# The expert with most tokens of the first eight groups goes first, and two of its tiles run while the last group is routed

**Profile.** One profiled execution on the slowest core, in us unless ns is written; L12 is line 12 of the kernel. 1 busy time (PEld: TensorE's weight loads), 2 busy tenths in 40 slices (PEclk: granted clock), 3 DMA queues, 4 the chain that ended last, 5 costly groups with the idle time before them and its releaser, 6 DMA issues.

```text
span 930.6 us, 21732 instructions
## 1 busy us (share of the span) xinstructions
PE 884.8 (95%) x8176; PEld 795.8 (86%) x8177; DVE 370.1 (40%) x817; ACT 265.4 (29%) x484; POOL 162.0 (17%) x228
## 2 busy tenths in 40 slices
PE   9899999999999999999999999999489999999994
PEld 6888999989899898999989899897378888788883
DVE  5677894214223231322314223235573233624431
ACT  4564543212121222212212121125142222413311
POOL 6774203300000000000000000000123331432321
PEclk9999999999999999999999999999699999999998
DMA  9995733110000100000010000005421114315110
GB/s 243 253 239 170 234 119 107 60 46 2 12 34 0 45 0 23 23 11 34 0 43 2 11 34 0 23 1 204 142 85 56 45 35 149 120 38 206 41 35 18
DMA packets 62032, 68.47 MB, mean 74 GB/s; under 512 B 30238, under 2 KB 46750, under 8 KB 61984
## 3 DMA queue, kind: packets, MB, share of 16 engines
q1 hardware_dynamic: 55280, 45.20, 16.0%
q0 software_dynamic: 6560, 22.56, 7.9%
q10 hardware_dynamic: 144, 0.01, 0.0%
HBM read 54.11 MB, written 14.69 MB: 74 GB/s over the span
## 4 chain that ended last, share of the span: by engine, by line
PE 90%; DMA 3%; issue 2%; DVE 2%; ACT 1%; POOLq 0%; POOL 0%; SPq 0%; ACTq 0%; DVEq 0%
PE bank L1089 34%; PE bank L1110 16%; PE bank L1232 11%; PE bank L1213 9%; PE bank L981 4%; PE bank L1058 4%; PE bank L1005 4%; PE bank L1225 2%; DMA xg<-y_rows,row_in 2%; PE bank L1126 2%; PE bank L1041 1%; PE bank L1119 1%; PE bank L1196 1%; DMA out<-o_sb,row_out 1%; DMA k_sb<-kT 1%
## 5 line engine op out<-in xcount | busy, mean ns | idle before, releaser
L762 DVE TENSOR_TENSOR prod<-silu,bank 128x256 f32<-128x256 f32 x108 | 45.5, 421 | 251.6 <-ACT silu L552 251.6
L1089 PE MATMUL bank<-x_hi,wg_hi 128*128 128x256 f32 x432 | 125.3, 290 | 0.0
L1089 PE MATMUL bank<-x_hi,wv_hi 128*128 128x256 f32 x432 | 122.3, 283 | 0.0
L1089 PE MATMUL bank<-x_lo,wv_hi 128*128 128x256 f32 x432 | 122.3, 283 | 0.0
L1089 PE MATMUL bank<-x_hi,wv_lo 128*128 128x256 f32 x432 | 122.2, 283 | 0.0
L1089 PE MATMUL bank<-x_hi,wg_lo 128*128 128x256 f32 x432 | 122.2, 283 | 0.0
L1089 PE MATMUL bank<-x_lo,wg_hi 128*128 128x256 f32 x432 | 122.1, 283 | 0.0
L552 ACT ACTIVATE silu<-bank 128x256 f32<-128x256 f32 x108 | 41.5, 384 | 253.0 <-PE bank L1089 253.0
L1110 PE MATMUL bank<-wo_hi,h_hi 128*128 128x512 f32 x216 | 85.8, 397 | 0.0
L1110 PE MATMUL bank<-wo_hi,h_lo 128*128 128x512 f32 x216 | 84.3, 390 | 0.0
L1110 PE MATMUL bank<-wo_lo,h_hi 128*128 128x512 f32 x216 | 84.2, 390 | 0.0
(11 more groups left out here) (192 smaller groups left out, 1602.4 us busy)
## 6 DMA issues: line engine op xcount, KB each, us to landing
e_w<-w SPq DMA_DIRECT2D x32, 512.0 KB, 5.5
stage<-w_out POOLq DMA_DIRECT2D x16, 384.0 KB, 4.1
x_in<-x_rows SPq DMA_DIRECT2D x9, 512.0 KB, 3.6
y_rows<-y_sb SPq DMA_DIRECT2D x18, 256.0 KB, 2.0
k_sb<-kT SPq DMA_DIRECT2D x16, 256.0 KB, 5.4
v_sb<-v SPq DMA_DIRECT2D x16, 256.0 KB, 5.5
q_sb<-qT SPq DMA_DIRECT2D x16, 256.0 KB, 3.3
x_rows<-x_sb SPq DMA_DIRECT2D x16, 256.0 KB, 3.4
```

The source lines that it names most:

```text
L762: dve.tensor_tensor(prod[:, c % 2, :], silu[:, c % 2, :], bank[2 + c % 2][:, 0:GT], ALU.mult).then_inc(prod_ready, 1)
L1089: mm = pe.matmul(acc[:, 0:GT], w[:, k, cols], x[:, k, :], start=(k == 0 and i == 0), stop=(k == KC - 1 and i == 2))
```

**Timings so far.**

| | before |
|---|---|
| median of 3 runs | 933.75 us (932.15 to 936.49) |
| the profiled execution | 932.3 us, span 930.6 us |
| TensorE busy | 884.8 us (95%) |
| VectorE, ScalarE, GpSimd busy | 370.1, 265.4, 162.0 us |
| mean granted TensorE clock | 0.986 |
| chain that ended last | TensorE 90%, DMA 3%, issue 2%, VectorE 2% |

**Computes.**

```python
x = attention(q, k, v, w_phi)                     # (2304, 512)
g = x @ w_gate; silu = g / (1 + np.exp(-g))       # 512 -> 1536
y = (silu * (x @ w_val)) @ w_out                  # (2304, 512)
logits = y @ w_router                             # (2304, 8)
e_idx = np.argmax(logits, axis=1)
probs = softmax(logits)
gate_w = probs[np.arange(N), e_idx]
eom = 1.0 / (1.0 + np.exp(-(y @ w_output_gate)))
for e in range(8):
    mask = e_idx == e
    h = np.maximum(y[mask] @ w1[e], 0.0)          # 512 -> 1024
    out[mask] = gate_w[mask, None] * eom[mask, e, None] * (h @ w2[e])
```

**Change tried.** Which expert is first is now decided in the middle of the last group's hidden layer: the one that has most tokens of groups 0 to 7. Its first two lists of 128 tokens (all of groups 0 to 7) are read from `places` before the last group is in them. They are gathered once the last hidden layer is done, and the two tiles' matmuls stand in TensorE's program between the steps of the last group's routing; VectorE and ScalarE have their parts between the steps of routing and tables. The scales of tokens of the first 16 tiles are computed and stored first (`scale_early`), those of all of them later. The loop over tiles starts at tile 2. The second layer accumulates in bank 7 and no longer in bank 4. The cores of the diff, engine by engine:

```diff
+            def early_gather(t):
+                pool.indirect_dma_start(xg[:], None, y_rows[0:EARLY * P, :],
+                                        bass.IndirectOffsetOnAxis(ap=early_rows[:, t:t + 1], axis=0),
+                                        bounds_check=EARLY * P - 1, oob_is_err=False).then_inc(xg_in, 16)
+
+            def scale_lookup(rows, n, at):
+                pool.indirect_dma_start(scale_in[:], None, rows, bass.IndirectOffsetOnAxis(ap=at, axis=0),
+                                        bounds_check=n - 1, oob_is_err=False).then_inc(sc_in, 16)
+
+            def scatter(t, rows):
+                pool.wait_ge(o_ready, alone(pool, t + 2))
+                pool.indirect_dma_start(out, bass.IndirectOffsetOnAxis(ap=rows, axis=0), o_sb[:], None,
+                                        bounds_check=NT - 1, oob_is_err=False).then_inc(o_out, 16)
+
+            pool.wait_ge(gv_done, NG * FC)
+            pool.wait_ge(early_ready, 1)
+            for t in range(TT):
+                pool.wait_ge(y_out[t], 16 * NG)
+            early_gather(0)
+            pool.wait_ge(early_at_ready, 1)
+            pool.wait_ge(scale_out, 16)
+            scale_lookup(scale_early, EARLY * P, early_at[:, 0:1])
+            pool.wait_ge(xt_done, 1)
+            early_gather(1)
+            scatter(0, early_rows[:, 0:1])
+
+
+            pool.wait_ge(rows_ready, 1)
             for t in range(TT):
                 pool.wait_ge(y_out[t], 16 * NG + 16)
-            pool.memset(xg[:], 0.0).then_inc(consts, 1)
-            pool.memset(scale_in[:], 0.0).then_inc(consts, 1)
-            pool.wait_ge(consts, 8)
-            pool.wait_ge(rows_ready, 1)
 
...
+            def exps(c0, c1, groups):
+                act.wait_ge(g_rows, 2 * groups)
+                act.activation(r_e[:, c0:c1], r_d[:, c0:c1], ACT.Exp).then_inc(r_act, 1)
+                act.activation(r_s[:, c0:c1], r_z[:, c0:c1], ACT.Exp, scale=-1.0).then_inc(r_act, 1)
+
+            def store_scales(rows, cols, n):
+                act.wait_ge(scale_ready, n)
+                act.dma_start(rows.rearrange("(p t) o -> p (t o)", p=P), r_scale[:, 0:cols]).then_inc(scale_out, 16)
+
+            def rows_high(t):
+                act.wait_ge(xt_done, t + 1)
+                act.activation(xgT_hi[:], bank[2][:], ACT.Copy).then_inc(xthi_ready, 1)
+
             hidden(NG - 1)
+            exps(0, EARLY, NG - 1)
             for c in range(CH):
                 e_high(c // HALF, c, c % HALF)
                 if c == HALF - 1:
                     y_copy(NG - 1, 0)
+                    rows_high(0)
+            store_scales(scale_early, EARLY, 1)
             y_copy(NG - 1, 1)
 
-
-
-            act.wait_ge(g_rows, 2 * NG)
-            act.activation(r_e[:], r_d[:], ACT.Exp).then_inc(r_act, 1)
-            act.activation(r_s[:], r_z[:], ACT.Exp, scale=-1.0).then_inc(r_act, 1)
-
-
-            def rows_high(t):
-                act.wait_ge(xt_done, t + 1)
-                act.activation(xgT_hi[:], bank[2][:], ACT.Copy).then_inc(xthi_ready, 1)
-
-            act.wait_ge(y_done, NG * TT)
-            act.wait_ge(y_out[0], 16 * NG + 16)
-            act.wait_ge(y_out[1], 16 * NG + 16)
-            rows_high(0)
-            act.wait_ge(scale_ready, 1)
-            act.dma_start(scale_rows.rearrange("(p t) o -> p (t o)", p=P), r_scale[:]).then_inc(scale_out, 16)
-            act.wait_ge(tab_ready, 1)
-            tiles = act.value_load(table[0:1, T_TILES:T_TILES + 1], min_val=1, max_val=SLOTS)
-            with act.Fori(0, tiles) as t:
-                act.wait_ge(l1_done, t * 2 + 1)
-                act.activation(h_sb[:, 0:512], bank[0][:], ACT.Relu).then_inc(ha_ready, 1)
-                act.wait_ge(ht_done, t * 2 + 1)
-                act.activation(hT_hi[:, 0:512], bank[3][:], ACT.Copy).then_inc(hthi_ready, 1)
-                rows_high(t + 1)
-                act.wait_ge(ht_done, t * 2 + 2)
-                act.activation(hT_hi[:, 512:1024], bank[6][:], ACT.Copy).then_inc(hthi_ready, 1)
-
...
+            relu(0, 0)
+            h_high(0, 0)
+            relu(0, 1)
+            rows_high(1)
+            h_high(0, 1)
+            exps(EARLY, TILES, NG)
+
+            relu(1, 0)
+            h_high(1, 0)
+            relu(1, 1)
+            store_scales(scale_rows, TILES, 2)
+            h_high(1, 1)
+            rows_high(2)
+            share(1)
...
+            def choose_first():
+
+
+                chained[0] = (NG - 1) * STEPS_R + STEPS_0
+                then(dve.tensor_reduce(keys[:, 3, 2:3], count[:], AX.X, ALU.max))
+                then(dve.tensor_scalar(keys[:, 0], count[:], keys[:, 3, 2:3], None, ALU.is_ge))
+                then(dve.tensor_tensor(keys[:, 0], keys[:, 0], rev[:], ALU.mult))
+                then(dve.tensor_reduce(keys[:, 3, 0:1], keys[:, 0], AX.X, ALU.max))
+                then(dve.tensor_scalar(keys[:, 3, 1:2], keys[:, 3, 0:1], -1.0, float(E), ALU.mult, ALU.add))
+                dve.tensor_copy(first_e[:], keys[0:1, 3, 1:2]).then_inc(first_known, 1)
+                then(dve.tensor_scalar(keys[:, 1], rev[:], keys[:, 3, 0:1], -float(E), ALU.is_equal, ALU.mult))
+                then(dve.tensor_tensor(keys[:, 2], iota_f[:, 0:E], keys[:, 1], ALU.add))
+                then(dve.tensor_tensor(no_later[:], over_tiles(keys[:, 2], E), over_experts(keys[:, 2], E), ALU.is_le),
+                     dve.tensor_tensor(earlier[:], over_tiles(keys[:, 2], E), over_experts(keys[:, 2], E), ALU.is_lt))
+
+            def by_part(dst, rows, part, tile, n, ready):
+                then(dve.tensor_scalar(part[:], rows[:], P - 1, None, ALU.bitwise_and),
+                     dve.tensor_scalar(tile[:], rows[:], 7, None, ALU.logical_shift_right))
+                dve.scalar_tensor_tensor(out=dst[:], in0=part[:], scalar=float(n), in1=tile[:],
+                                         op0=ALU.mult, op1=ALU.add).then_inc(ready, 1)
+
+            def early_places():
+
+
+                dve.wait_ge(placed, NG - 1)
+                dve.wait_ge(first_known, 1)
+                first = dve.value_load(first_e[0:1, 0:1], min_val=0, max_val=E - 1)
+                dve.tensor_scalar(early_rows[:], places[:, bass.ds(first * TILES, 2)], -1.0, None, ALU.add
+                                  ).then_inc(early_ready, 1)
+                dve.wait_ge(early_ready, 1)
+                by_part(early_at, early_rows, early_part, early_tile, EARLY, early_at_ready)
+
+            def scales(c0, c1, n):
+
+                dve.wait_ge(r_act, 2 * n)
+                then(dve.tensor_reduce(r_sum[:, c0:c1], r_e[:, c0:c1], AX.X, ALU.add),
+                     dve.tensor_scalar(r_s1[:, c0:c1], r_s[:, c0:c1], 1.0, None, ALU.add))
+                then(dve.scalar_tensor_tensor(out=r_s1[:, c0:c1], in0=r_sum[:, c0:c1], scalar=1e-9, in1=r_s1[:, c0:c1],
+                                              op0=ALU.add, op1=ALU.mult))
+                dve.reciprocal(r_scale[:, c0:c1], r_s1[:, c0:c1]).then_inc(scale_ready, 1)
+
...
+                    if last and c == 6:
+                        choose_first()
+                    if last and c == 10:
+                        early_places()
...
+            def h_low(t, half):
+                dve.wait_ge(hthi_ready, t * 2 + (half + 1))
+                at = slice(half * 512, (half + 1) * 512)
+                dve.tensor_tensor(hT_lo[:, at], bank[6 if half else 3][:], hT_hi[:, at], ALU.subtract).then_inc(ht_ready, 1)
+
+            def scaled(t):
+                dve.wait_ge(l2_done, t + 2)
+                if not isinstance(t, int):
+                    dve.wait_ge(ro_ready, alone(dve, t))
+                elif t:
+                    dve.wait_ge(ro_ready, t)
+                dve.wait_ge(sc_in, t * 16 + 16)
+                dve.tensor_scalar(o_sb[:], bank[7][:], scale_in[:, 0:1], None, ALU.mult).then_inc(o_ready, 1)
+
+            scales(0, EARLY, 1)
             for c in range(CH):
                 e_low(c // HALF, c, c % HALF)
+                if c == HALF - 1:
+                    rows_low(0)
                 if c == HALF + 1:
                     y_turned(NG - 1, (NG - 1) * 6 + 4, 0)
             y_turned(NG - 1, (NG - 1) * 6 + 5, 1)
             last = (NG - 1) * STEPS_R + STEPS_0 + FIRST
+            assert chained[0] == (NG - 1) * STEPS_R + STEPS_0 + FIRST
             choose(NG - 1, last)
+            h_low(0, 0)
             place_tokens(NG - 1, last)
             one_hots(NG - 1)
+            h_low(0, 1)
+            rows_low(1)
             add_places(NG - 1)
...
+            scaled(0)
...
+            scales(EARLY, TILES, 2)
+            h_low(1, 0)
+            by_part(scale_at, place_rows, at_part, at_tile, TILES, scale_at_ready)
+            h_low(1, 1)
+            shares()
+            rows_low(2)
+            share(1)
+            scaled(1)
...
+                else:
+                    turn_rows(0)
                 output(g, 1, 0, FC // 2)
...
+            pe.wait_ge(elo_ready, HALF)
+            pe.wait_ge(xt_ready, 1)
```

(141 more changed lines are left out.)

90 lines of the change are left out of this document (26 added, 64 removed).

**After the run.** The kernel now needs 1.1% less time.

The changed kernel took 923.88 us (median of 4 runs, 921.58 to 926.61) against 933.99 us of the kernel before in the same comparison. The ratio is 0.9891, with a 95% interval from 0.9862 to 0.9921. The forecast was 920 us, in a range from 913 to 928. The time is in the range and the sign is right; the gain is 10 us where 14 were forecast.

The account below looks back on a forecast made before the run. TensorE waiting for routing bounds the tail: 48.1 us hold two tiles (24.6), leaving 23.5; less 2.5 of staying matmuls, the ceiling is about 21. Some 7 to 8 come back, so about 13.5 gained: 920 us, range 913 to 928.

Parts of the forecast that it names:

- A ceiling of 21 us: TensorE between last output layer and third tile: 23.5 us hole less 2.5 us of staying routing matmuls, at most about 21 us.
- The first gather: Leaves with the first expert's weight loads, takes 7.94 us if contended; TensorE waits 1 to 2 us in the output layer.
- Splits before the first tile: Splitting eight chunks of weights with the extra copies may hold the first tile by 1 us.
- place and second half: Placing the last tokens and the first tile's second half wait for VectorE for about 1 us.
- low parts of the second tile: On VectorE the tables stand ahead of the second tile's low parts, costing about 1 us.
- The third gather: Third tile's gather needs the tables, leaves with the second expert's load, again near 8 us, and costs about 3 us.
- Nothing behind the third tile: Last stage works at 12.28 us a tile as before, the number of tiles being the same; no loss counted.
- The way to the other side, a new order of experts: Two small experts in sequence: loads and splits outlast a tile, about 12 us each, 24 lost, 944 us; slower 0.03.

**Why the prediction was right, and where its sum was off.**

The change wins because two tiles of the first expert, 12.28 us of matmuls each, now fill the time in which TensorE had waited for the last group's routing, the tables and two gathers. From the end of the last output layer to the first matmuls of the third tile it took 48.1 us before and 34.9 us after, and the clock stayed at full speed from 650 to 668 us, where it had been granted at 0.50 to 0.70. With the gather of the second tile put behind the tables, so that one tile only is early, the kernel took 933.5 us, a ratio of 0.9987, with 9.16 us of wait in front of that tile. It still won 6.6 of the 13.2 us up to the third tile, and lost 6.3 behind it by the second of the two stalls told below, so the run does not show that one tile alone is worth nothing.

Point by point:

- **A ceiling of 21 us.** The prediction took 23.5 us of hole, less 2.5 us of routing matmuls that stay (2.3 in the trace). This held: with the rows of the third tile gathered early as well and the second expert's weights split in no part of the second tile, the time from the last output layer's start to the end fell from 300.5 to 281.2 us, that is by 19.3 (one trace each, good to some 2 us).
- **The first gather, 1 to 2 us of wait.** It took 7.76 us beside the first expert's load, as the 7.94 us of the contended gather before had said, and TensorE waited 0.53 us.
- **Splits before the first tile 1 us, place and second half 1 us, low parts of the second tile 1 us.** Up to the third tile's rows TensorE waited 0.34 us in all for anything but the first gather. This part of the sum was too dark by some 2.7 us.
- **The third gather, 3 us.** This is the term that was mis-sized. The prediction gave it near 8 us beside the second expert's load, which is right (issued at 673.84, turned at 682.01), but not its wait, which was 5.28 us. Behind the wait TensorE was at half clock: six matmuls of the second layer and a turn took from 682.01 to 685.49, where they take about 1.8 us at full clock (0.23 us from one to the next and some 0.4 for the turn), so some 1.6 us more. Some 7 us in place of 3. Up to here the waits and the slow clock come to 7.8 us against the 7 to 8 of the forecast, but only because this term was too small by about as much as the four terms above it were too large; that they fit together is luck.
- **Nothing behind the third tile.** Here a term was missing. The kernel splits the second expert's weights inside the second tile, and in VectorE's program the second tile's scaling stands behind the splits. Its second layer had ended at 685.49, late by the third tile's gather, but the scaling ran at 690.84, right behind the last split. Its scatter left at 692.48, and the gather of the fifth tile stands behind that scatter in GpSimd's program: it left at 703.46, and TensorE waited 2.46 us for it, until 706.88. From the third to the fifth tile it took 28.0 us in place of 24.6.
- **The sum.** To the third tile 13.2 us were won after the output layer and 1.2 lost in it, which leaves 12.0, some 1.5 less than the waits alone would leave: 0.66 for the turn of the first tile's rows, which the sum had left out, and some 0.8 in small pieces that no wait shows. 3.4 were lost behind it; that is 8.6 of the 8.7 us by which the time from the output layer's start to the end fell in the traces, against 13.5 forecast. The timed runs gave 10.1 us, and 9.9 when the two kernels were timed again. The forecast time is inside its range, and the gain came out at some three quarters of what was forecast.
- **The way to the other side, a new order of experts, 24 us.** It could not occur with these inputs, for the expert with most tokens (1152) is the lowest-numbered one used. With only the choice changed the kernel took 935.2 us, a ratio of 1.0003.

That the loss is these two stalls is shown by removing them. With the rows of the third tile gathered early, which moves the second expert's load by 1 us only, the kernel took 919.9 us (ratio 0.9849). With only the split taken out of the second tile it was 922.2 us (0.985). With both it was 916.8 us (0.9819, against 0.9891 for the changed kernel). So each stall costs some 4 us by the ratios, and the two nearly add.

A second way to remove the first stall shows a trap. With only the second expert's load held back behind the third gather, the gather took 3.51 us in place of 8.2, but the weights came some 6 us later to the splits, TensorE waited 5.54 us for ScalarE behind them, and the time stayed (925.4 us). With the split moved as well it was 919.6 us, and with the load held back behind the fourth tile's gather too, 917.4 us.

Where the routing stands inside the two tiles matters as well, by some 4 us of the time from the last output layer to the end (295.7 against 291.9). With the routing, and on VectorE most of the tables, in front of the tiles the kernel took 928.8 us: 5.1 us of waits came back on TensorE, and although most was given back up to the third tile, the tables, and with them the load and the later gathers, came 2 us later. By the timed runs the price is less sure: the intervals of the two ratios, 0.9909 to 0.9953 and 0.9862 to 0.9921, touch.

One thing stays open. In the ten traces with early tiles the MLP started between 148.8 and 153.2 us, in the three without them between 145.6 and 148.3, though TensorE's program ahead of it is the same. The shift sits in idle time of TensorE for which the profile shows no releaser: ahead of the MLP it sums to 2.6 to 5.4 us in those three traces and 5.5 to 7.2 us in the ten. The same program moved by 2.7 us from one execution to the next, and the timed runs show a larger gain (10.1 us) than the two profiled executions (6.4 us), not a smaller one. But the two groups of traces do not overlap, so it may as well belong to the programs; the cause was not found.

**What to carry to other kernels.**

To fill a wait with work that does not need its result is worth what the engines' next dependence allows: look for the next transfer that still hangs on the tables, and for what it collides with, before you count the whole hole as won. When a bulk load and a small gather become ready at the same event, issue the gather first and let the load wait for it, if nothing on the path needs the load soon; and do not place work that waits for the load ahead of work on the path, in the program of an engine that runs in order. When the removal of a stall shows no gain, look at what else the edit moved: here the load held back for the gather took 925.4 us, as before, and the same gather freed without moving the load took 919.9.

**What the runs showed of the hardware.**

- An indirect gather of 128 rows of 2 KB took 3.4 to 3.5 us with the DMA engines nearly free, and 7.3 to 8.2 us (from issue until its rows were turned, for the longest) beside a 4 MB load; stretches of 8 us within that load had the DMA engines at 0.97 to 1.00 and 362 to 392 GB/s. The Trainium skill, page "DMA: Bandwidth & Descriptors", section "Queues, rings and completion order", says that each DMA engine takes turns between its queues packet by packet; in the changed kernel's trace the gather was slowed and landed before the last of the load's eight pieces was issued (10.6 us after the first). That does not test the rule, since the program keeps at most four of the pieces of 512 KB in flight, and no run here tells turns from waiting for those four.
- After TensorE stood idle for 5.28 us the stretch from 676 to 684 us had a granted clock of 0.69, a mix of its two levels, 1.2 and 2.4 GHz, and the matmuls of 512 columns behind the gap came every 0.43 us in place of 0.23. The Trainium skill, page "TensorE: Matmul & The Clock Gate", section "What's actually happening", gives the lower level to an idle engine; this trace agrees.
- VectorE's small operations took the same time beside the tiles as alone. From the last adding of places to the end of the tables it was 7.1 us before (655.62 to 662.71) and 7.8 us in the changed kernel (662.91 to 670.68), and a scaling of 0.75 us stood between them there. So a chain that is interleaved with tile work is stretched by that work: the tables came 20.0 us after the output layer in the changed kernel, and 15.5 before.
